# Scores of a pair's two heads over all 128 rows, with k kept zero-padded

## The edit

`krT` gets three blocks of 128 columns in place of two: the transposed k of head 0 with zeros in the rows of head 1, the transposed k of head 1 with zeros in the rows of head 0, and the transposed r of both. The zeros are written once, by GpSimd, at the start. ScalarE makes three copies in place of one: rows 0 to 63 of k to the first block, rows 64 to 127 of k to the second, and all rows of r to the third. The two scores products then each take all 128 rows of their k block against all 128 rows of r. The product of r with the state reads the third block.

```diff
-        krT = sb("krT", [P, 2, 2 * P])
+        krT = sb("krT", [P, 2, 3 * P])
-        krT_third = y1_flat[:, 1024:1024 + 2 * P]
+        krT_third = y1_flat[:, 1024:1024 + 3 * P]
 # GpSimd, at the start
+            for t in (krT[:, :, 0:2 * P], krT_third[:, 0:2 * P]):
+                pool.memset(t, 0.0).then_inc(pads_done, 1)
-            pool.wait_ge(pads_done, 5)
+            pool.wait_ge(pads_done, 7)
 # ScalarE, read_turned
-                act.copy(kr_of(i, a), turn_bank(i, a)[:, 0:2 * P]).then_inc(turned_read, 1)
+                kr, src = kr_of(i, a), turn_bank(i, a)
+                for e in range(2):
+                    rows = slice(e * HP, (e + 1) * HP)
+                    act.copy(kr[rows, e * P:(e + 1) * P], src[rows, 0:P])
+                act.copy(kr[:, 2 * P:3 * P], src[:, P:2 * P]).then_inc(turned_read, 1)
 # TensorE, scores
                 for e in range(2):
-                    rows = slice(e * HP, (e + 1) * HP)
-                    last = pe.matmul(scores_of(i, a, e), kr[rows, 0:P], kr[rows, P:2 * P],
+                    last = pe.matmul(scores_of(i, a, e), kr[:, e * P:(e + 1) * P], kr[:, 2 * P:3 * P],
                                      start=True, stop=True, skip_group_check=True)
 # TensorE, outputs
-                    pe.matmul(yb[:, cols], kr_of(i, a)[:, P:2 * P], state[:, pair, :], start=True, stop=False,
+                    pe.matmul(yb[:, cols], kr_of(i, a)[:, 2 * P:3 * P], state[:, pair, :], start=True, stop=False,
                               skip_group_check=True)
```

More of the change, by code:

```diff
@@ L580, in step @@
                     input_hi_y1(i, n // NF + 1, n % NF - 3)
-            act.wait_ge(pads_done, 5)
+            act.wait_ge(pads_done, 7)
             act.activation(junk[:, 0:1], stat[:, 4:5], ACT.Sigmoid)
@@ L703, in update_state @@
                 elif a < PAIRS:
-                    dve.wait_ge(pads_done, 5)
+                    dve.wait_ge(pads_done, 7)
                 for e in range(2):
@@ L1053, in _ @@
             pe.wait_ge(r0_done, 1)
-            pe.wait_ge(pads_done, 5)
+            pe.wait_ge(pads_done, 7)
             for q in range(UNIT_LEAD + 2):
```

## The computation

```python
for t in range(S):
    kt, vt, rt = k[:, :, t], v[:, :, t], r[:, :, t]
    cur = np.einsum('bhd,bhe->bhde', u[None] * kt, vt)
    y[:, :, t] = np.einsum('bhd,bhde->bhe', rt, state + cur)
    state = w[None, :, :, None] * state + np.einsum('bhd,bhe->bhde', kt, vt)
x = y.transpose(0, 2, 1, 3).reshape(B * S, H * D)
xn = x / np.sqrt(np.mean(x * x, axis=-1, keepdims=True) + 1e-06) * rms_g
g = xn @ w_gate
x = (g * (1 / (1 + np.exp(-g))) * (xn @ w_val)) @ w_out      # first layer
gate = 1 / (1 + np.exp(-(x @ w_gate2)))
out = (gate * (x @ w_val2)) @ w_out2                          # second layer
```

## Baseline

| | |
|---|---|
| median of 3 runs | 1111.69 us (1111.34 to 1127.48) |
| span of the profiled execution | 1127.9 us |
| PE busy | 1110.7 us, 98% of the span, 6604 records |
| DVE, ACT, POOL busy | 449.5 (40%), 307.8 (27%), 227.5 us (20%) |
| chain that ended last | PE 96%; scores line L923 (into `ps_t`) 3% |
| granted TensorE clock, first 8 of 40 slices | 7 5 7 9 9 9 9 9 tenths |
| all DMA queues | 12.3% of 16 engines' span |

### One profiled run, no edit

One profiled execution on the slowest core, in us unless ns is written; L12 is line 12 of the kernel. 1 busy time (PEld: TensorE's weight loads), 2 busy tenths in 40 slices (PEclk: granted clock), 3 DMA queues, 4 the chain that ended last, 5 costly groups with the idle time before them and its releaser, 6 DMA issues.

```text
span 1127.9 us, 17409 instructions
## 1 busy us (share of the span) xinstructions
PE 1110.7 (98%) x6604; PEld 1062.5 (94%) x6604; DVE 449.5 (40%) x1017; ACT 307.8 (27%) x651; POOL 227.5 (20%) x226
## 2 busy tenths in 40 slices
PE   8999999999999999999999999999999999999997
PEld 7889899999899998999999999999999999999997
DVE  4655455554555554555543332222222222222221
ACT  2124322222222222222222443222222222222222
POOL 4545622222222222222210462010101010101000
PEclk7579999999999999999999999999999999999999
DMA  7204211111111111111101240000000000000000
GB/s 158 71 22 120 70 22 22 22 22 23 23 23 35 30 22 24 22 22 22 22 1 43 78 129 5 1 22 1 22 1 22 3 19 5 16 9 12 14 8 24
DMA packets 101701, 34.69 MB, mean 31 GB/s; under 512 B 76657, under 2 KB 101618, under 8 KB 101618
## 3 DMA queue, kind: packets, MB, share of 16 engines
q1 hardware_dynamic: 101618, 33.57, 12.0%
HBM read 28.84 MB, written 4.72 MB: 30 GB/s over the span
## 4 chain that ended last, share of the span: by engine, by line
PE 96%; DVE 2%; issue 1%; ACT 0%; DMA 0%; POOL 0%; SPq 0%; DVEq 0%; ACTq 0%
PE up L974 55%; PE acc L1017 26%; PE ps_t L923 3%; PE ps_y L952 3%; PE ps_y L955 1%; PE ps_y L948 1%; PE ps_t L911 1%; PE ps_t L912 1%; PE up L1041 1%; PE acc L952 1%; PE up L955 1%; DVE y L731 1%; PE ps_t L965 1%; PE up L923 0%; DVE x_lo L737 0%
## 5 line engine op out<-in xcount | busy, mean ns | idle before, releaser
L974 PE MATMUL up<-x_hi,w_hi 128*128 128x384 f32 x1152 | 402.9, 350 | 0.7 <-DVE x_lo L737 0.7
L974 PE MATMUL up<-x_lo,w_hi 128*128 128x384 f32 x1152 | 387.4, 336 | 0.0
L974 PE MATMUL up<-x_hi,w_lo 128*128 128x384 f32 x1152 | 387.1, 336 | 0.0
L751 DVE TENSOR_TENSOR hid<-up,hid 128x384 f32<-128x384 f32 x192 | 107.1, 558 | 353.9 <-PE up L974 353.9
L974 PEld LDWEIGHTS up<-x_hi,w_hi 128*128 128x128 f32 x1152 | 216.8, 188 | 11.0 <-DVE x_lo L737 1.1
L974 PEld LDWEIGHTS up<-x_lo,w_hi 128*128 128x128 f32 x1152 | 217.4, 189 | 0.0
L974 PEld LDWEIGHTS up<-x_hi,w_lo 128*128 128x128 f32 x1152 | 217.0, 188 | 0.0
L545 ACT CAST h_hi<-hid 128x384 fp32r<-128x384 f32 x192 | 98.8, 514 | 384.6 <-DVE hid L751 384.6
L539 ACT ACTIVATE hid<-up 128x384 f32<-128x384 f32 x192 | 94.6, 493 | 261.9 <-PE up L974 261.9
L756 DVE TENSOR_TENSOR h_lo<-hid,h_hi 128x384 fp32r<-128x384 f32 x192 | 122.5, 638 | 73.3 <-ACT h_hi L545 71.5
L1017 PE MATMUL acc<-h_hi,w_hi 128*128 128x384 f32 x288 | 103.4, 359 | 0.0
(11 more groups left out here) (141 smaller groups left out, 1269.1 us busy)
## 6 DMA issues: line engine op xcount, KB each, us to landing
raw<-in_r SPq DMA_DIRECT2D x22, 192.0 KB, 2.8
raw<-in_k SPq DMA_DIRECT2D x22, 192.0 KB, 3.4
raw<-in_v SPq DMA_DIRECT2D x22, 192.0 KB, 3.6
out<-raw SPq DMA_DIRECT2D x7, 576.0 KB, 3.0
y<-in_moe_w_gate SPq DMA_DIRECT2D x12, 192.0 KB, 2.7
y<-in_moe_w_val SPq DMA_DIRECT2D x12, 192.0 KB, 3.1
y<-in_moe_w_out SPq DMA_DIRECT2D x12, 192.0 KB, 3.4
raw<-in_moe_w_gate SPq DMA_DIRECT2D x12, 192.0 KB, 2.6
```

The source lines that it names most:

```text
L751: dve.tensor_tensor(hid[:, n % 2, :], up[(2 * n + 1) % 3][:, 0:TB], hid[:, n % 2, :], ALU.mult).then_inc(hid_done, 1)
L974: last = pe.matmul(out_ap, lhs, rhs, start=(done == 0), stop=(done == total - 1))
```

## A guess before measuring

TensorE, busy 98% of the span, was taken as the bound; 0.63 - 0.48 = 0.15 us saved per unit, 81 x 0.15 = 12 us, nothing at the start, gave 1099.5 us, range 1092 to 1109.

## Measured

Change in run time: -1.1%.

The changed kernel takes 1098.88 us (median; 1097.92 to 1099.38), the kernel before 1111.34 and 1111.69 us in the two executions whose start ran at TensorE's full clock. The ratio is 0.9893 (95% interval 0.9877 to 0.9910), so 1.1% faster. In about half of the executions of the kernel before, and in the profiled one, the start runs at TensorE's lower clock and the time is some 16 us longer; the ratio leaves those executions out.

What follows compares the result with a forecast made beforehand.

Steps and rivals of the forecast that it cites:

- 12 us saved: In the 81 units between the first layer's gate and value products: 0.15 us saved each, 81 x 0.15 = 12 us.
- 0.63 us for a unit's scores: Before the change, last gate to second value product: 0.97 us against 0.34 for two dense steps; only part is work.
- 0.48 us for four records: Full-array scores of one unit, heads in sequence: 0.5 us as upper bound, 0.45 if the last record's tail is hidden.
- a step of the prediction: ScalarE's copies beside the layers: three take at most 1.1 us from 304.12, end by 305.3, before scores at 305.58, and hide.
- What it feared most: Three copies over 1.5 us, scores wait 0.2 us in all 81 units, serial heads save nothing: about 1125 us.
- costed the first 15 units at half clock: At the start: four full-array records take 0.85 us against 0.87 before, so nothing gained.
- lesser case: At the start: fuller products bring the full clock, 15 us more saved, about 1085 us; over 2% faster had chance 0.08.

## Afterwards

### Why the prediction was right

The prediction said 1099.5 us, from 12 us saved; measured were 1098.88 and a ratio of 0.9893 (0.9877 to 0.9910). The main cause is the one it gave: TensorE no longer changes to half-array products and back in each of the 81 units beside the first layer. With the padded tile and the three copies but each head again on its 64 rows, the distance from the last gate product to the second value product went back from 0.79 to 0.97 us in the median unit. With all 128 rows in those 81 units alone, the time from the first gate product to the end was 12.6 us shorter than before; with all 128 rows in the 15 units at the start alone, the kernel took the time of before (ratio 1.0001).

**The half-array products have a fixed price.** The prediction read 0.63 us for a unit's scores and held only part of it to be work. Leaving one head's product out changed nothing (0.96 us of distance for 0.97), so the heads ran side by side; issuing both a second time added 0.23 us. Work is 0.23 us and the price 0.40. The Trainium skill, TensorEngine Tiling (Array Packing), section Key Properties, says that changing the tiling mode drains TensorE, and that different tiles can load weights and multiply in parallel. The trace fits both, with 0.40 us for the way there and back and a second head that is free; that the price is a drain no row shows by itself.

**A full-array head cost less than forecast.** The prediction took 0.48 us for four records, between two bounds. They take 0.44, and with one head left out the distance fell by 0.22. The saving per unit was thus 0.18 us and not 0.15, in the median unit: 81 x 0.18 = 14.6 us.

**The three copies do not hide everywhere.** Here a step of the prediction failed: it placed the copies by one unit, in which they end in time, and said so of all. What it feared most, copies of over 1.5 us that hold up every unit, did not come: they take 0.80 us in place of 0.37. But in 16 of the 81 units of the changed kernel, nearly every fourth, the distance is 0.85 to 1.01 us, together 2.6 us over the 0.79 of most others. In those ScalarE has the mean square of the chunk (L524) to do before the copies (L518, L519). The timeline of such a unit, with the last gate product (L979) and the weight load of the scores (L928):

```profile
158.81 0.52 ACT L524 ACTIVATE junk<-y 128x384 bf16<-128x384 f32 x1 [1.54 <-DVE y L732]
...
159.33 0.51 ACT L518 COPY krT<-ps_t 64x128 f32<-64x128 f32 x2
...
159.86 0.27 ACT L519 COPY krT<-ps_t 128x128 f32<-128x128 f32 x1
159.96 0.34 PE L979 MATMUL up<-x_hi,w_lo 128*128 128x384 f32 x1
...
160.25 0.30 PEld L928 LDWEIGHTS ps_t<-krT 128*128 128x128 f32 x2 [0.27 <-issue]
```

The copy of r ends at 160.13, after the weight load of the scores could have begun with the gate product of 159.96; it begins at 160.25 and finds 0.27 us of idle. The profile calls that "issue", not a wait for ScalarE. But in all 16 the load begins 0.05 to 0.12 us after the copy of r has ended, and in the 62 units of 0.79 us the copy ends at least 0.3 us before the last gate product starts. In the kernel before, the same unit's copy started at 178.98, took 0.35 us and ended at 179.33, before the last gate product at 179.61. Two other units waited for the copy already before (distances of 1.98 and 2.14 us) and wait longer now (2.44 and 2.42), and there the profile names ScalarE:

```profile
109.58 0.48 PE L928 MATMUL ps_t<-krT 128*128 128x128 f32 x2 [1.36 <-ACT krT L519]
```

Over all 81 units the distances fell from 81.5 to 70.0 us. Of these 11.5 us some 0.7 are the lower clock under the first unit of the profiled execution of before (1.67 us), so the scores gained about 10.8 us. Outside the distance each unit took 0.03 us less, some 2 us in all, which no step foresaw and whose cause is open. Together that is near the 12.8 us measured (1111.69 to 1098.88). That the sum of 12 came so close is luck: 14.6 us if every unit had gained, less nearly 4 for the units that wait, and 2 from elsewhere.

**The start gave nothing, as forecast, but the profile of before misled about it.** The prediction costed the first 15 units at half clock and named, as a lesser case, that fuller products would bring the full clock and 15 us. But the 1111.69 us from which it started already have the full clock there: the kernel before with one head left out beside the layers, which still has half-array products at the start, reached its first gate product at 48.0 us, and the changed kernel at 48.5. The row of the former shows its clock (window, busy time and records of each engine, granted clock, DMA share, GB/s):

```profile
10.00:40.00 30.00, 28.37 (x218) 22.67 (x216) 24.57 (x70) 9.11 (x22) 25.04 (x27) 1.00 0.66 152
```

There was no gain to be had there over the 1111.69 us that the forecast started from. The profile was one of the longer executions (1127.9 us), and the difference was nearly all before the first gate product. How often the start has the lower clock is another matter, which the last section counts.

### What to carry to other kernels

Between dense full-array products, a pair of half-array products that run side by side can cost more than the same two in sequence on the full array with zeros: here 0.23 us of work and 0.40 for the change against 0.44 and nothing. By these numbers the halves catch up when two pairs share one change: with both products issued twice, the distance from the layers' last product before the scores to their second one after was 1.20 us, against 0.79 + 0.44 = 1.23 on the full array, an estimate. Look at what the operand's extra copies do in the busiest unit, not in a typical one, and compare a profile's span with the median before its stages are put into a sum.

### What the runs showed of the hardware that was not expected

A fixed price for the change of the array's shape shows in three places: 0.10 us more before the first half-array record (0.27 us after the last gate product in place of 0.17), 0.10 us more between a head's first two records (0.21 us in place of 0.11), and 0.20 us more from the last half-array record to the second value product (0.48 us in place of 0.11 + 0.17). None of it is recorded as a wait for another engine.

The clock at the start is not settled by the kernel's text. With half-array products the same first 15 units ran at 1.2 GHz from 12 to 65 us in one execution (granted clock 0.50, TensorE busy 52.1 of 53 us) and at 2.4 GHz from 10 to 40 us in another (1.00, 28.4 of 30 us). The shape of the products there seems to have a part in it. In one batch on one chip, all ten executions of the kernel with full-array products at the start alone had a granted clock of 0.992 or more over the span. Of 37 executions of kernels with half-array products at the start, 15 had 0.993 or more, 19 had 0.973 to 0.975, and three lay between. The changed kernel had 0.994 or more in all four of its executions. So beside the 1.1% the change may spare the 16 us of a start at the lower clock, as the prediction's lesser case had it. How the shape of the products would do this stays open.
